# Output gates through tanh, one group at a time on ScalarE, in a fused mLSTM and two mixtures of experts

**Profiler page.** How to read it: one execution, slowest core, us unless ns; L and a number is a source line. 1 busy time by engine, 2 the same in 40 slices (tenths; PEclk the granted TensorE clock), 3 DMA queues, 4 the chain that set the end, 5 groups by cost and what they waited for, 6 DMA issues and landing times.

```text
span 993.2 us, 19111 instructions
## 1 busy us (share of the span) xinstructions
PE 980.8 (99%) x7253; PEld 921.1 (93%) x7253; DVE 520.6 (52%) x1066; ACT 323.8 (33%) x666; POOL 174.9 (18%) x162
## 2 busy tenths in 40 slices
PE   9899999999999999999999999999999999999998
PEld 5688887579899999999999999999999999999997
DVE  5777775236565454444444444544444444445444
ACT  2544232132233333333333333333333333333332
POOL 4467752123004300030011002000300030000000
PEclk9799999999999999999999999999999999999999
DMA  6776669892001100200020002000200020000111
GB/s 175 221 252 210 196 206 346 312 304 64 1 1 30 47 0 0 75 1 0 0 74 0 0 0 74 0 0 0 74 0 0 0 74 0 0 1 21 40 40 60
DMA packets 23677, 71.95 MB, mean 72 GB/s; under 512 B 3600, under 2 KB 7440, under 8 KB 21584
## 3 DMA queue, kind: packets, MB, share of 16 engines
q1 hardware_dynamic: 23344, 70.94, 22.5%
q10 hardware_dynamic: 288, 0.39, 0.1%
HBM read 63.72 MB, written 3.93 MB: 68 GB/s over the span
## 4 chain that ended last, share of the span: by engine, by line
PE 98%; ACT 1%; issue 1%; POOL 0%; DVE 0%; DVEq 0%; POOLq 0%
PE bank L893 23%; PE bank L894 23%; PE bank L892 23%; PE bank L882 9%; PE bank L556 4%; PE bank L504 3%; PE bank L474 2%; PE bank L548 2%; PE bank L491 2%; PE bank L1145 1%; PE bank L519 1%; PE bank L1105 1%; PE bank L1124 1%; PE bank L569 1%; PE bank L529 1%
## 5 line engine op out<-in xcount | busy, mean ns | idle before, releaser
L906 DVE SCALAR_TENSOR_TENSOR h_lo<-bank,h_hi 128x384 fp32r<-128x384 f32 x512 | 285.1, 557 | 365.5 <-ACT h_hi L901 365.2
L893 PE MATMUL bank<-w_lo,h_hi 128*128 128x320 f32 x1536 | 474.7, 309 | 0.0
L894 PE MATMUL bank<-w_hi,h_lo 128*128 128x320 f32 x1536 | 474.1, 309 | 0.0
L892 PE MATMUL bank<-w_hi,h_hi 128*128 128x320 f32 x1536 | 473.7, 308 | 0.0
L901 ACT ACTIVATE h_hi<-bank 128x384 fp32r<-128x384 f32 x512 | 251.3, 491 | 509.5 <-PE bank L882 509.5
L894 PEld LDWEIGHTS bank<-w_hi,h_lo 128*128 128x128 f32 x1536 | 288.8, 188 | 0.0
L892 PEld LDWEIGHTS bank<-w_hi,h_hi 128*128 128x128 f32 x1536 | 288.3, 188 | 0.0
L893 PEld LDWEIGHTS bank<-w_lo,h_hi 128*128 128x128 f32 x1536 | 287.8, 187 | 0.0
L882 PE MATMUL bank<-cT,a_buf 128*128 (+1 forms) x512 | 174.1, 340 | 0.0
L882 PEld LDWEIGHTS bank<-cT,a_buf 128*128 128x128 f32 x512 | 96.3, 188 | 3.9 <-issue 3.8
L1434 DVE SCALAR_TENSOR_TENSOR acc<-bank,prob,acc 128x320 f32 (+1 forms) x171 | 92.4, 541 | 3.0 <-PE bank L894 2.9
(11 more groups left out here) (176 smaller groups left out, 492.0 us busy)
## 6 DMA issues: line engine op xcount, KB each, us to landing
s_w<-in_s_w SPq DMA_DIRECT2D x8, 1280.0 KB, 7.7
raw<-in_m_w SPq DMA_DIRECT2D x8, 1280.0 KB, 5.7
nat<-in_nat SPq DMA_DIRECT2D x24, 372.0 KB, 5.0
s_w<-in_s_w SPq DMA_DIRECT2D x16, 512.0 KB, 6.4
m_w<-in_m_w SPq DMA_DIRECT2D x8, 1024.0 KB, 15.1
qk<-in_qk_t SPq DMA_DIRECT2D x48, 160.0 KB
out<-acc SPq DMA_DIRECT2D x8, 480.0 KB, 2.8
s_w<-in_s_w SPq DMA_DIRECT2D x8, 256.0 KB, 6.2
```

The costliest lines, as they stand in the source:

```text
L892: pe.matmul(dst, h_hi[j % HBUF][:, cols], w2_hi[par][:, j, :], start=j == 0, stop=False)
L893: pe.matmul(dst, h_hi[j % HBUF][:, cols], w2_lo[par][:, j, :], start=False, stop=False)
L894: last = pe.matmul(dst, h_lo[j % HBUF][:, cols], w2_hi[par][:, j, :], start=False, stop=j == FJ - 1)
L906: dve.scalar_tensor_tensor(h_lo[j % HBUF][:, :], bank[6 + j % 2][:, 0:TB], 0.0, h_hi[j % HBUF][:, :].bitcast(F32), ALU.max, ALU.subtract). ...
```

**Starting point.**

- median of 3 runs: 995.25 us (993.14 to 996.48)
- the profiled execution: 994.86 us, span 993.2 us
- PE busy: 980.8 us, 99% of the span
- DVE, ACT, POOL busy: 520.6, 323.8, 174.9 us
- chain that ended last: 98% PE, 1% ACT, 1% issue
- mean granted clock of PE: 0.991

**Computes.**

```python
def _attn_ref(q, k, v, i_gate, f_gate, o_gate):     # B, H, S, D = 4, 8, 768, 40
    for t in range(S):
        ...
        C = f_stab * C + i_stab * outer(v_t, k_t)
        n = f_stab * n + i_stab * k_t
        h_tilde = C @ q_t
        denom = np.maximum(np.abs(n . q_t), 1.0)
        o = 1.0 / (1.0 + np.exp(-o_gate[:, :, t]))
        y[:, :, t] = o * h_tilde / denom
...
x = _moe_ref(x=attn_out, **moe_kwargs)      # logits = x @ phi, softmax over tokens and slots, 8 experts
return _moe2_ref(x=x, **moe2_kwargs)        # 8 experts on all tokens, 8 Sinkhorn steps
```

**Modification.** Each group's gate is opened by itself: Tanh of half the gate, then Identity with bias 1, which gives twice the sigmoid. The denominator is doubled in an operation of DVE that was there already. POOL waits for the gate of its group. Ahead of the first group PE runs 7 products of ones instead of 9.

```diff
         def open_out(i):
 
             g = tile_of(i)
-            phase = over_phases(i // B)
             pool.wait_ge(sem("num_scaled"), i + 1)
-            pool.wait_ge(sem("sig_ready"), phase + 1)
+            pool.wait_ge(sem("gate_open"), i + 1)
...
     def attention_act(act):
-        def open_gates(phase):
-
-            lo, hi = PHASES[phase]
-            act.wait_ge(sem(f"o_in{phase}"), 16)
-            o = x[:, :, :].rearrange("p (b c) d -> p b c d", c=NC)[:, :, lo:hi, :]
-            act.activation(o, o, ACT.Sigmoid).then_inc(sem("sig_ready"), 1)
+        def open_gate(i):
+
+            act.wait_ge(sem(f"o_in{over_phases(i // B)}"), 16)
+            o = x[:, tile_of(i), :]
+            act.activation(o, o, ACT.Tanh, scale=0.5).then_inc(sem("gate_tanh"), 1)
+            act.wait_ge(sem("gate_tanh"), i + 1)
+            act.activation(o, o, ACT.Identity, bias=1.0).then_inc(sem("gate_open"), 1)
...
             if i < B and i != 2:
                 copy_first(i)
-            if i == 1:
-                open_gates(0)
+            if 1 <= i <= 6:
+                open_gate(i - 1)
+            if i >= 6:
+                open_gate(i)
             if i == 2:
                 exp_columns(1, bank[5])
-            if i == 3:
-                open_gates(1)
             if i == 5:
                 split_gates(2)
             if i == 6:
                 exp_columns(2, bank[0])
-            if i == 9:
-                open_gates(2)
...
         pe.wait_ge(sem("ones_ready"), 1)
-        keep_busy(pe, 9, bank[7])
+        keep_busy(pe, 7, bank[7])
...
-            dve.tensor_scalar(absden[:, :], absden[:, :], 1.0, None, ALU.max).then_inc(sem("absden_ready"), 1)
+            dve.tensor_scalar(absden[:, :], absden[:, :], 1.0, 2.0, ALU.max, ALU.mult).then_inc(sem("absden_ready"), 1)
```

**Estimate beforehand.** PE, busy 99% of the span, bounds the kernel; time can be won only where it idles, runs fillers or runs at low clock, all in the first 60 us. 1.7 + 0.8 + 0.7 + 2.0 = 5.2 us gives 990.0, range 985.5 to 994.0.

**Outcome.** About level: a run takes 0.48% less time than it did.

The changed kernel took 990.48 us (median of 16 runs, 986.60 to 995.33) against 995.22 us (16 runs, 993.14 to 1000.41). The ratio is 0.9952, with a 95% interval of 0.9936 to 0.9967: 4.8 us faster, and by at least 3.3. The profiled execution took 992.83 us, span 991.1 us; it is one of the longer ones of the changed kernel, so its trace shows less than the median gain.

What follows compares the result with a forecast made beforehand.

Steps and rivals of the forecast that it cites:

- The first gate's term: First groups' gate: Tanh and Identity take about 0.95 us instead of 2.55; PE's product at 34.80 comes 1.6 to 1.7 sooner.
- The second block's term: Second block of gates, before the exp of 52.02: smaller pieces give back PE's idle 0.8 us, if Tanh needs no load.
- The start's term: Ahead of the first group: two products fewer can win 1.4 us, part lost at the second group's qk; 0.7 counted.
- The clock's term: Low clock at 36 to 39 and 54 to 57 us: shorter gaps may save one spell, about 4 or 1.7; 2 counted.
- The room on ACT after 62 us: After 62 us: some 21 us of added ACT work in small pieces fits, and PE does not wait.
- The strongest other way: Each group's gate: Tanh and Exp share no table, two loads cost 2.56 us; 1000 us or more; chance of slower 0.08.

**Why the prediction was right, and where its terms were not.**

**The main cause.** The forecast was 990.0 us and 990.48 was measured; the direction and the size are right. What was won is mostly PE's clock between 35 and 60 us, and the shorter gate is what lets it stay up. Before the change the first block of gates with its table load kept ACT for 2.57 us, POOL and then PE stood behind it, and after that gap PE ran mostly at 1.2 GHz (granted clock 0.50 and 0.55 in 35 to 45 us); a second spell followed at 55 to 60 (0.69). With three filler products in the first gap and the gates untouched the kernel took 990.54 us, ratio 0.9950, with a granted clock of 1.00 throughout 35 to 60: in the median the clock alone is worth as much as the change, although the product behind the gap came 0.7 us later. The clock is not all of it: seven of the sixteen runs of the changed kernel took 986.60 to 988.29 us, while none of the six with the filled gap came under 989.48; the change also makes the wait itself shorter. With the new gates and the start left as it was the kernel took 989.88 us, ratio 0.9949.

**The first gate's term, 1.6 to 1.7 us: right.** The estimate was 0.95 us for Tanh and Identity on one group, and 0.98 was measured. With the new gates alone the product that waited for POOL moved from 34.80 to 32.98 us, 1.8 sooner. In the profile of the full change only 0.4 of it is visible, since that execution had lost 1.3 us in the first group.

**The second block's term, 0.8 us: a step that failed.** The prediction took PE's idle 0.82 us for the exp as something that smaller pieces give back. The wait for the exp did go, but with the gates opened one by one PE waits 0.67 us close behind that place, for DVE's numden, the sum of numerator and denominator. This second wait is of the change's own making. The third group's gate, opened by itself, is ready only after 45 us; POOL's multiply moves from 40.99 to 45.93, and its spread_rows (the rows of the gates' sums, spread for PE) then runs beside DVE's scan of the gates, which takes 2.53 us where it took 0.94, and numden stands behind the scan. With the first four gates opened as one block and the rest singly the scan took 1.00 us and PE waited for neither. So the 0.8 could be had, but not by single gates in these places.

**The start's term, 0.7 us: a step that failed.** Seven products instead of nine, alone, gave 995.62 us, ratio 1.0002 (0.9987 to 1.0017): nothing. The prediction saw that part would be lost at the wait for the second group's qk, but not that all of it would be: before the change that weight load already stood 0.24 us for the transfer, so an earlier start had next to no room. In the trace of the kernel with seven products alone, its longest execution, the first group starts 1.3 us sooner, PE then waits 1.41 us for that transfer, and the next products take 2.08 us instead of 1.16. With the new gates and nine products a start that came 1.1 us sooner by chance was lost likewise, in waits for qk of 1.21 and 0.56 us. The prediction also counted the clock as something that only the later gaps touch: in 10 to 15 us it was 1.00 in all six traces with nine products, and 0.64 and 0.82 in the two with seven.

**The clock's term, 2 us: the right mechanism, mis-sized.** The prediction priced the two spells at about 4 and 1.7 us and then counted 2. With the new gates alone PE's second product of queries and keys behind the first gap (the second scores) is 4.6 us sooner, of which 1.8 is the shorter wait and 2.8 the clock; the gap was shortened, not closed, and PE still ran 35 to 40 us at 0.66. These are single executions: with the first four gates as one block it came 1.3 us sooner too, with the gap ending where it did before. By the medians the new gates alone gave 5.1 us; less 1.8 for the wait, that leaves some 3.3 for the clock and the rest (an estimate), against the 2 counted. The second spell, 1.7 us, was gone in the profiled executions with single gates by Tanh, but also in those of Tanh in blocks and of the filled gap, so it hangs on less than the later gates. That the sum came out within 0.5 us is in part luck: 1.5 us that did not come (0.8 and 0.7) stood in for what the clock gave beyond the 2.

**The room on ACT after 62 us: right.** PE's waits between 62 and 240 us are the same before and after, 0.8, 0.7 and 0.2 us. The doubling of the denominator costs nothing that the trace shows: DVE's operation takes 0.17 us before and after.

**The strongest other way was not taken.** It was that Tanh and Exp don't share a table, so that each group pays two loads. The kernel after shows one table load in its first stage, at 6.80 us. The Trainium skill says so under ScalarE: Activation LUTs, Table sets: the hidden batching unit: exp and tanh lie in the same set, and sigmoid is the anchor of another; the trace agrees, with seven loads before and one after. How real the danger was is shown by Sigmoid in single pieces, with its loads: 997.88 us, 8 more than with Tanh in the same places. The prediction had said 1000 or more for that case, which was too high by 2.

**Small pieces or fewer table loads?** Neither alone. Tanh in the three old blocks, with no switch at all, took 996.97 us (ratio 1.0030), since two passes over the third block kept ACT for 6.8 us and PE waited 1.47 us for the copy of xT behind it. In its profiled execution all of the loss came late: at the first routing product (58.43 us) that kernel was 3.4 us ahead of the one before (61.83), as far as the changed kernel (58.30). These are single executions; the seven products alone, with the old gates, stand at 63.57. Small pieces with a load on each side, Sigmoid, took 997.88 us. So in the first 62 us the blocks by Tanh did as well as single gates in the traces at hand, and it was the third block that cost them more; a kernel that cuts up only that one was not run. Opening only the first four gates as one block, and the rest singly, took 992.55 us (ratio 0.9970): by the ratios some 2 us hang on the first gates, some 3 on the later ones, with overlapping intervals.

**What stays open.** Why the spell at 54 to 57 us follows the wait of 0.82 us before, while after the same wait of 0.83 us in the kernel with the filled gap none came, is not shown by any run; nor was it tried whether the changed kernel with a filled gap gains more.

**What to carry to other kernels.**

A gap of 1 to 2 us on PE can cost more than itself: look at the granted clock of the 10 us behind it, and price the products there at both levels before pricing the wait. It need not: behind the wait of 1.21 us at 22.56, in the kernel with the gates alone, the clock stayed at 1.00. To learn whether a gain is a wait or the clock, fill the gap with products that nobody reads: it gives back the clock's part and leaves the wait. When an operation is moved, look also at what then runs beside it on other engines: here a later gate put an operation of POOL beside a scan of DVE, and the scan took 2.53 us and not 0.94. And when a function is swapped to avoid a table switch, count also how long its pieces hold the engine; a gate of 0.98 us fits in a group's period of 5.6 us, a block of 6.8 does not.

**What the runs showed of the hardware.**

The same program does not get the same clock in every execution. Of the 16 runs of the changed kernel, the seven with a mean granted clock of 0.994 or 0.995 took 986.60 to 988.29 us, the nine with 0.988 to 0.992 took 989.80 to 995.33. The Trainium skill notes under TensorE: Matmul & The Clock Gate, What's actually happening, that the slow start of one kernel varies from run to run; the traces agree: the products of ones ahead of the first group ran from 1.07 us in both, but ended at 9.08 us with 14 records in the profile after and at 9.96 us, also with 14, with seven products alone; with nine products they ended at 11.95 us before the change and at 10.87 with the gates alone. So a filler of a fixed number of products ends at a time that is not fixed, and may leave a gap of 1.6 us or of 0.6. The granted clock in the rows does not show this start: it stands at 1.00 in the first 5 us, where five records of these products fill 3.93 us.

DVE's scan of 128x384 took 0.94 to 1.00 us in the five traces in which POOL's spread_rows (128x1024) did not run beside it, 2.53 us in the two in which it ran beside it almost throughout (with the change and with the gates alone), and 1.45 with Sigmoid in single pieces, where they overlapped in part. What of the two engines gets in each other's way was not tested.

The clock also fell where PE had no recorded idle time: 0.66 in 205 to 210 us after the change, with PE busy 5.00 of 5.00, and some 1.5 us lost. The same dip (0.91 as the mean of 200 to 220 us) stands in the profiles of seven products alone, of Tanh in blocks and of Sigmoid in single pieces, and not in those of the kernel before, of the gates alone, of the first four as a block and of the filled gap. No run here ties it to anything that was changed.
